# Experts on one core: two weight tiles of the second group in places of their own, and the routing transposes moved into its layers

**Profiler page.** One profiled execution on the slowest core, in us unless ns is written; L12 is line 12 of the kernel. 1 busy time (PEld: TensorE's weight loads), 2 busy tenths in 40 slices (PEclk: granted clock), 3 DMA queues, 4 the chain that ended last, 5 costly groups with the idle time before them and its releaser, 6 DMA issues. The chain is left out here.

```text
span 817.2 us, 13705 instructions
## 1 busy us (share of the span) xinstructions
PE 771.6 (94%) x5264; PEld 626.8 (77%) x5264; DVE 463.8 (57%) x956; ACT 315.2 (39%) x653; POOL 177.0 (22%) x112
## 2 busy tenths in 40 slices
PE   6879999999999999999999999999999999998776
PEld 2338878787877777899999999999899999984323
DVE  7997767766676766776544544443443353445223
ACT  7966565656665756342211211211111121133212
POOL 6774345434553350010100100100010000000000
PEclk9999999999999999999999999999999999999997
DMA  6899444246226301610100100010000017681999
GB/s 199 250 342 337 186 157 149 77 146 213 77 106 202 108 18 53 192 41 1 39 1 1 39 2 1 0 39 1 1 1 0 1 52 256 214 304 33 353 352 318
DMA packets 52480, 99.26 MB, mean 121 GB/s; under 512 B 6208, under 2 KB 22336, under 8 KB 50368
## 3 DMA queue, kind: packets, MB, share of 16 engines
q1 hardware_dynamic: 52416, 98.39, 36.1%
HBM read 82.97 MB, written 15.41 MB: 120 GB/s over the span
## 5 line engine op out<-in xcount | busy, mean ns | idle before, releaser
L988 ACT ACTIVATE g_hi<-g 128x384 fp32r<-128x384 f32 x96 | 50.5, 526 | 302.9 <-DVE g L953 302.9
L949 DVE TENSOR_SCALAR neg<-h,alpha 128x384 f32<-128x384 f32 x96 | 59.3, 618 | 181.6 <-PE h L914 181.2
L820 ACT ACTIVATE prob<-prob,nmax 128x576 f32<-128x576 f32 x128 | 98.9, 773 | 94.9 <-DVE nmax L770 94.8
L770 DVE CUSTOM_DVE_ANT_0 prob<-scores,bias 128x576 f32<-128x576 f32 x128 | 91.6, 753 | 67.7 <-PE scores L698 53.8
L914 PE MATMUL h<-x_hi,w_in_hi 128*128 128x384 f32 x384 | 129.7, 338 | 0.0
L914 PE MATMUL h<-x_hi,w_in_lo 128*128 128x384 f32 x384 | 129.0, 336 | 0.0
L914 PE MATMUL h<-x_lo,w_in_hi 128*128 128x384 f32 x384 | 129.0, 336 | 0.0
L929 PE MATMUL y<-w_out_hi,g_hi 128*128 128x512 f32 x288 | 112.5, 391 | 0.0
L929 PE MATMUL y<-w_out_hi,g_lo 128*128 128x512 f32 x288 | 112.1, 389 | 0.0
L929 PE MATMUL y<-w_out_lo,g_hi 128*128 128x512 f32 x288 | 112.1, 389 | 0.0
L698 PE MATMUL scores<-k_hi,q_st 128*128 128x288 f32 x336 | 97.0, 312 | 3.3 <-DVE nmax L770 2.2
(11 more groups left out here) (151 smaller groups left out, 1227.9 us busy)
## 6 DMA issues: line engine op xcount, KB each, us to landing
expert_weights<-moe_w_dram SPq DMA_DIRECT2D x24, 1024.0 KB, 7.9
qk_raw<-qk_dram SPq DMA_DIRECT2D x16, 1184.0 KB, 5.7
expert_weights<-moe_w_dram SPq DMA_DIRECT2D x16, 512.0 KB, 9.2
bias_rows<-out_sb SPq DMA_DIRECT2D x24, 288.0 KB, 4.3
v<-v_dram SPq DMA_DIRECT2D x16, 320.0 KB, 2.9
bias<-bias_rows SPq DMA_DIRECT2D x16, 288.0 KB, 3.3
x_raw<-inverses SPq DMA_DIRECT2D x12, 384.0 KB, 5.1
out_dram<-xx SPq DMA_DIRECT2D x18, 256.0 KB, 3.7
```

Of the source, the lines that this page charges most:

```text
L770: dve.tensor_tensor_reduce(out=self.prob_of(s).rearrange("p (a b) -> p a b", a=2), in0=self.scores[n % 2][:, :, 0:HALF], in1=ak.bias[:, s] ...
L820: act.activation(self.prob_of(s), self.prob_of(s), ACT.Exp, bias=self.nmax[:, k:k + 1], scale=-1.0, accum_out=keep.total[:, u % 2, col:col ...
L949: dve.tensor_scalar(self.neg[n % 2][:], bank, 0.0, keep.alpha[:, f:f + 1], ALU.min, ALU.mult).then_inc(self.neg_made, 1)
L988: act.activation(self.g_hi[n % 3][:], self.g[n % 2][:], ACT.Copy).then_inc(self.g_hi_made, 1)
```

**Starting point.**

| | before |
|---|---|
| device time, median of 3 runs | 820.01 us (818.77 to 820.04) |
| profiled execution, its own time | 818.93 us |
| its span | 817.2 us |
| TensorE matmul busy | 771.6 us (94%) |
| VectorE busy | 463.8 us (57%) |
| ScalarE busy | 315.2 us (39%) |
| mean DMA rate over the span | 121 GB/s |

**Task.**

```python
def _moe2_ref(x, phi, w1, w2):          # x: 2304 x 512, 8 experts, 4 slots each, F = 1024
    logits = x @ phi                    # 2304 x 32
    d = softmax over the tokens of logits
    slot_input = (d.T @ x).reshape(E, S_per_e, D)
    for e in range(E):
        h = np.maximum(slot_input[e] @ w1[e], 0.0)
        slot_out[e] = h @ w2[e]
    slot_out = slot_out.reshape(n_slots, D)
    c = softmax over the slots of logits
    return (c @ slot_out).astype(np.float32)
```

**Modification.**

- Two new places of 1 MB hold tiles 0 and 1 of the second group. The first lies over x_hi and the first part of x_lo, which the MLP is done with, and the second over the later spread_hi, spread_lo and pick. SyncE issues both loads at the beginning of the experts' stage without a wait.
- Every later tile n of the second group goes into place n - 2 of the sixteen, not into place n, and waits for that place.
- Since c's high and low parts and the spread slots now lie where the two tiles were, they are written only after the first half of the second group's first layer. The first group's pick_slots, which followed the first group's layers, now follows the matmuls of the second half. The six chunks of c are transposed in pairs: after the matmuls of the first half, after those of the second, and among those of the last layers' first column half. ScalarE and VectorE take their parts in that order.
- late_xt moves to x_lo's place, and two short rows of the token softmax move to inv_rows.

```diff
@@ Kept
-        self.x_hi = sb("x_hi", [P, D_TILES, MLP_CHUNK], F32R)
-        self.x_lo = sb("x_lo", [P, D_TILES, MLP_CHUNK], F32R)
+        with ExitStack() as split:
+            self.x_hi, self.x_lo = (split.enter_context(nc.sbuf_tensor(name, [P, D_TILES, MLP_CHUNK], F32R))
+                                    for name in ("x_hi", "x_lo"))
+        self.early_tile, self.late_xt = sb("early_tile", [P, ABREAST, 512]), sb("late_xt", [P, 2 * 512])
...
+def expert_place(g, k, i):
+
+    n = 4 * k + i
+    if g == 0:
+        return k, i
+    return divmod(n - EARLY_TILES, 4) if n >= EARLY_TILES else None
+
+
+def expert_tile(weights, g, k, i):
+
+    if expert_place(g, k, i) is None:
+        return weights["early"][4 * k + i][:]
+    k, i = expert_place(g, k, i)
     order = {1: OUT_LOW_AT, 2: IN_HIGH_AT, 3: OUT_HIGH_AT}
     return weights[i][:, order[i][k] if i in order else k]
...
@@ experts: memory
+        with ExitStack() as early:
+            second_early = early.enter_context(nc.sbuf_tensor("second_early", [P, ABREAST, 512], F32))
+        weights = {**weights, "early": (mk.early_tile, second_early)}
+        spread_hi, spread_lo = (sb(name, [P, D_MODEL], F32R) for name in ("spread_hi", "spread_lo"))
+        pick = sb("pick", [P, groups, 2, 3 * SLOTS], F32R)
...
@@ experts: SyncE
                 for n in range(4, 4 * groups):
                     for i in range(4):
-                        sp.wait_ge(weights_used, used_after(n - 4, i))
+                        freed = expert_place(1, n - 4, i)
+                        if freed is not None:
+                            sp.wait_ge(weights_used, used_after(*freed))
                         load_expert_tile(sp, mk, weights, w1, w2, n // 4, n % 4, i)
@@ experts: TensorE
+                def turn_c(c):
+                    if c == 0:
+                        pe.wait_ge(c_made, 2)
+                    when(pe, c_lo_made, c - 1)
+                    for t in range(in_chunk):
+                        last = pe.transpose(c_bank[c % 2][0:3 * SLOTS, P * t:P * t + P],
+                                            c_rep[c][:, 3 * SLOTS * t:3 * SLOTS * (t + 1)], ident)
+                    last.then_inc(c_turned, 1)
+
                 def first_layers(g):
                     for half in range(halves):
...
                             last.then_inc(weights_used, 1)
+                        if g == 1:
+                            if half == 1:
+                                pe.wait_ge(pick_made, 1)
+                                pe.wait_ge(y_lo_made, 1)
+                                pick_slots(0, slice(0, D_MODEL), 0)
+                            turn_c(2 * half)
+                            turn_c(2 * half + 1)
                         pe.wait_ge(h_relu, halves * g + half + 1)
...
-                pe.wait_ge(pick_made, 1)
                 first_layers(0)
                 for half in range(halves):
                     second_layers(half)
-                pe.wait_ge(y_lo_made, 1)
-                pick_slots(0, slice(0, D_MODEL), 0)
-
-                pe.wait_ge(c_made, 2)
-                for c in range(chunks):
-                    when(pe, c_lo_made, c - 1)
-                    for t in range(in_chunk):
-                        last = pe.transpose(c_bank[c % 2][0:3 * SLOTS, P * t:P * t + P],
-                                            c_rep[c][:, 3 * SLOTS * t:3 * SLOTS * (t + 1)], ident)
-                    last.then_inc(c_turned, 1)
                 first_layers(1)
                 pe.wait_ge(ht_moved, 2 * halves)
                 for i in range(4):
                     last_layers(0, i)
+                    if i in (1, 2):
+                        turn_c(i + 3)
                 pe.wait_ge(first_slots_made, 1)
                 pick_slots(1, slice(0, 256), 1)
@@ experts: VectorE
-                for c in range(chunks):
+                def c_low(c):
                     at = c_split[c][SLOTS:2 * SLOTS, :]
                     dve.wait_ge(c_hi_made, c + 1)
                     dve.tensor_tensor(at, c_bank[c % 2][SLOTS:2 * SLOTS, 0:MLP_CHUNK], at.bitcast(F32),
                                       ALU.subtract).then_inc(c_lo_made, 1)
+
+                take_low(0, slice(0, D_MODEL), 0)
+                c_low(0)
+                c_low(1)
                 take_hidden(2)
+                c_low(2)
+                c_low(3)
                 take_hidden(3)
+                c_low(4)
+                c_low(5)
@@ experts: ScalarE
-                act.activation(pick[:].rearrange("p g a s -> p (g a s)"), consts[:, P + SLOTS:CONST_COLS],
-                               ACT.Copy).then_inc(pick_made, 1)
...
-                take_layers(0)
+                take_layer(0)
+                take_layer(1)
+                take_layer(2)
+                act.activation(pick[:].rearrange("p g a s -> p (g a s)"), consts[:, P + SLOTS:CONST_COLS],
+                               ACT.Copy).then_inc(pick_made, 1)
                 take_high(0, slice(0, D_MODEL), 3)
+                c_high(0)
+                c_high(1)
+                take_layer(3)
                 act.wait_ge(picked, 1)
                 act.activation(slots, gather_bank[0:3 * SLOTS, :], ACT.Copy).then_inc(first_slots_made, 1)
-                for c in range(chunks):
-                    act.wait_ge(c_turned, c + 1)
-                    act.activation(c_split[c], c_bank[c % 2][0:3 * SLOTS, 0:MLP_CHUNK],
-                                   ACT.Copy).then_inc(c_hi_made, 1)
-                take_layers(1)
+                for c in range(2, chunks):
+                    c_high(c)
```

More of the change, by code:

```diff
@@ L80 @@
 PIECES = ((0, 1), (2, 3), (4,))
-SPARE = 2208
+SPARE = 672
+EARLY_TILES = 2
 def when(eng, sem, value):
@@ L124, in __init__ @@
         self.inv_stored = [sem(f"inv_stored{k}") for k in range(2)]
+        self.early_in = [sem(f"early_in{i}") for i in range(EARLY_TILES)]
         self.experts_in = [[sem(f"experts_in{k}_{i}") for i in range(4)] for k in range(4)]
@@ L238, in place_expert_weights, with expert_arrival @@
     return ctx.enter_context(nc.sbuf_tensor(f"{name}{i}", [P, 4, ABREAST, 512], F32))
-def expert_tile(weights, i, k):
+def expert_place(g, k, i):
[7 more added lines that the diff above has]
+    k, i = expert_place(g, k, i)
     order = {1: OUT_LOW_AT, 2: IN_HIGH_AT, 3: OUT_HIGH_AT}
     return weights[i][:, order[i][k] if i in order else k]
+def expert_arrival(keep, g, k, i):
+    if expert_place(g, k, i) is None:
+        return keep.early_in[4 * k + i]
+    k, i = expert_place(g, k, i)
+    return keep.experts_in[k][i]
 def load_expert_tile(sp, keep, weights, w1, w2, g, k, i):
     of_group = slice(ABREAST * g, ABREAST * (g + 1))
-    place = expert_tile(weights, i, k)
+    place, arrived = expert_tile(weights, g, k, i), expert_arrival(keep, g, k, i)
     if k >= 2 and g == EXPERTS // ABREAST - 1:
@@ L256, in load_expert_tile @@
             sp.dma_start(place[:, :, 256 * f:256 * (f + 1)],
-                         source.rearrange("e p f -> p e f")).then_inc(keep.experts_in[k][i], 16)
+                         source.rearrange("e p f -> p e f")).then_inc(arrived, 16)
         return
@@ L263, in load_expert_tile @@
         source = w2[of_group, row:row + P, :]
-    sp.dma_start(place, source.rearrange("e p f -> p e f")).then_inc(keep.experts_in[k][i], 16)
+    sp.dma_start(place, source.rearrange("e p f -> p e f")).then_inc(arrived, 16)
 class AttentionInputs:
@@ L1036, in experts @@
         x2, phi, consts = mk.scratch, mk.phi, mk.consts
+        with ExitStack() as early:
[3 more added lines that the diff above has]
+        pick = sb("pick", [P, groups, 2, 3 * SLOTS], F32R)
+        sb("under_early", [P, ABREAST * 512 - 2 * D_MODEL - groups * 2 * 3 * SLOTS])
         neg_logits = sb("neg_logits", [P, PACKS * P])
@@ L1039, in experts @@
         dcol = sb("dcol", [P, 16])
-        row = sb("row", [1, 3 * P + 3 * SLOTS])
+        row = sb("row", [1, P + 3 * SLOTS])
         strip_weights = sb("strip_weights", [P, SLOTS])
         ccol = sb("ccol", [P, 4, tiles])
+        late_xt = mk.late_xt[:]
         c_split = [x[0:3 * SLOTS, kt] for x in (mk.x_hi, mk.x_lo) for kt in range(d_tiles)][:chunks]
@@ L1054, in experts @@
             "p (t s) -> p t s", s=SLOTS) for k in range(2))
[L1055 to L1058, removed]
         sb("spare", [P, SPARE // 4])
@@ L1073, in experts @@
         gather_bank, out_bank = bank[4], bank[0:4]
-        weights_in = mk.experts_in
         weights_used = sem("weights_used")
@@ L1105, in experts @@
         halves_of_x2 = x2[:].rearrange("p t (a d) -> p (t a) d", a=2)
+        less_row, terms_row = (rows[0:1, :] for rows in mk.inv_rows)
         def pack_tiles(c):
@@ L1191, in first_layers @@
                         for kt in range(d_tiles):
-                            pe.wait_ge(weights_in[half][kt], 16 * (g + 1))
+                            early = expert_place(g, half, kt) is None
+                            pe.wait_ge(expert_arrival(mk, g, half, kt), 16 if early else 16 * (g + 1))
```

(33 more changed lines are left out.)

**Predicted.** The stretch behind the MLP was taken as bound by the transfers of the second group's weights. Removing 2.10 MB at 388 GB/s gave -5.4 us, early transfers counted as nothing, tail unchanged: likeliest 814.5 us, range 812.8 to 816.6.

**Outcome.** The edit saved 0.60% of the run time.

| | before | changed |
|---|---|---|
| device time, median of 9 runs each | 819.92 us (816.01 to 820.84) | 814.34 us (812.79 to 818.79) |
| ratio to before | 1 | 0.9940, 95% interval 0.9920 to 0.9959 |
| profiled execution, its own time / span | 818.93 / 817.2 us | 814.32 / 812.5 us |

The change made the kernel faster by 0.6%, 5.6 us by the medians. Run again beside the kernel before it gave 814.53 us against 819.35 us, a ratio of 0.9946 (0.9929 to 0.9963).

The account below looks back on a forecast made before the run.

Parts of the forecast that it names:

- The main cause: Second group's weight stream: two of sixteen 1.05 MB tiles leave it and go out when the experts' stage begins, before anything is freed.
- The size: Second group's weight stream: 2.10 MB removed at 388 GB/s, 5.4 us.
- The early transfers cost nothing: Beginning of the experts' stage: the two early tiles travel in rings that stand still; nothing counted for them.
- TensorE in time for the tiles: Last layers, first column: TensorE starts them at about 782.5, barely in time for the fourth tile, landing near 786.5.
- the first pair of transposes: Second group's first layer: moved transposes of the routing weights take 1.46 us for six.
- The step that did not hold: Last layers, second column: TensorE waits for tiles anyway, so a microsecond lost earlier is made good there.
- the tail: From the last load's landing to the end of the span: keeps its length, 13.25 us.
- some tenths: Sum of the forecast: some tenths of a us either way for the granted clock and the stores.
- The other side: Later picks and splits leave TensorE in gaps, clock at half from about 776 us, about 822 us; chance of slower 0.04.

**Why the prediction was right.**

**The main cause.** Two of the second group's sixteen 1.05 MB weight tiles no longer queue in the stream that can start only when the first group's first tile is used up; they travel earlier, while the DMA rings stand still. Shown by one added wait: with the same places and the same order of work, but the two loads held back until the first place is freed, the kernel took 819.14 us, as the kernel before (ratio 1.0002), against 814.3 us for the change. It is neither the places nor the new order of the transposes, but the moment of the two transfers. The new order alone, with all sixteen tiles in the stream, took 819.3 us; the old order with the two tiles left out of the stream took 815.77 us.

**The size.** The forecast was 5.4 us, the 2.10 MB of the two tiles at the 388 GB/s that whole tiles showed. Between the changed kernel and the one with the two loads held back, the fourth tile of the last layers' first column comes 5.3 us sooner, counted from the start of the first layer; against the new order with no early tile it is 5.1 us. The medians gave 5.6 us. The profiled executions of both these kernels had a granted clock of 0.50 from 796 to 804 us, in the second column, as the changed kernel's had from 789 to 799, so they lost clock in the same place. The Trainium skill ("HBM Reference", Specifications (TRN2)) has about 358 GB/s per core with both cores of a pair at work and about 425 GB/s for one alone; this kernel runs on one core and its stream showed 388 GB/s with whole tiles and 348 GB/s with half tiles, both below the figure for one core.

**The early transfers cost nothing** in these traces. From 733 to 739 us the rings went from 2 to 308 GB/s, and TensorE was busy for all 6.00 us both before and after. From the stage's first transpose to its first expert matmul took 23.9 us in either kernel (726.94 to 750.86, and 726.62 to 750.54).

**TensorE in time for the tiles.** The forecast had the last layers start at about 782.5 and TensorE barely in time for the first column's fourth tile. They started at 779.36, and TensorE waited 1.5 us for that tile. Of these 3.1 us, 2.1 lie ahead of the second group: TensorE was through the first group at 767.50 and not at 769.57, mainly because the first group's first half took 3.69 us at full clock in place of 5.38. The forecast had taken the slower figure over from the kernel before. The other 1.1 us lie in the second group itself (11.9 us, forecast 12.9), 0.7 of them in the first pair of transposes: it took 0.79 us on the path, against 1.46 in the forecast. In the second profiled execution of the changed kernel, in which that first half took 6.58 us, the last layers began at 782.62, as forecast. The error was harmless in both.

**The step that did not hold** in the profiled execution is that TensorE waits for tiles in the second column of the last layers, and with it that the tail behind the last landing keeps its 13.25 us. TensorE waited for no tile in the second column there. After the idle time at 783 to 787 us (0.54 of 2 us busy, then 1.37 of 2) its granted clock went from 1.00 to 0.50, that is from 2.4 to 1.2 GHz, the tiles took 1.87 us in place of 1.11 us, and it was through at 800.98. The last tile had landed at 796.6, 4.4 us sooner, and the tail behind that landing was 15.9 us. In the second profiled execution TensorE waited for the last tile, which landed at 799.09, and the tail was 13.1 us: there the step held. The forecast counted "some tenths" for the clock. Filling that idle time with five matmuls that nobody reads gave 812.15 us (6 runs) against 814.53 us (12 runs) for the changed kernel on the same chip, and in the profiled one the clock was at 1.00 from 789 to 799 us and the last tile's landing was the last thing waited for. So the clock in this stretch is worth 2.4 us by the medians, though from six runs only. By the Trainium skill ("TensorE: Matmul & The Clock Gate", Part 1) the low clock is the default state and activity releases it. The trace agrees on the fall, which came behind idle time; on the release it shows TensorE busy for all 10.00 us from 789 to 799 and the clock still at 0.50, rising only after 799 (0.63 from 799 to 801, 1.00 from 801 to 803).

That the sum came out all the same is in part luck. Between the two profiled executions the last tile landed 7.4 us sooner (803.95 to 796.6) and not 5.4, and the tail grew by 2.7 us (13.25 to 15.9). Against the forecast the one is 2 us better and the other 2.7 us worse, and they nearly cancel: the spans differ by 4.7 us. With the new order but all sixteen tiles in the stream the last tile landed at 801.8; so the two tiles account for 5.2 of the 7.4 us, and the other 2.1 us are a stream that ran late in the kernel before, 0.8 of them because its first place was freed later (752.54 against 751.71). The kernel before paid for the clock as well, only elsewhere: its first group's first half took 5.38 us at a granted clock of 0.74, and 3.69 us in the changed kernel's execution. A second profiled execution of the changed kernel lost 2.9 us there and had full clock in the second column, and its span was 812.2 us against 812.5 us. Where the clock is lost differs by execution; what decides it was not tested.

**Stream or TensorE at the end.** Each sets the end in some executions. With the changed kernel's last two tiles not loaded at all, the kernel took 815.54 us (ratio to before 0.9955), no less than with them. In its profiled execution, though, the time from the start of the experts' stage to the end was 83.0 us against 85.9 us, behind a stage that began 2.7 us later; whether a shorter stream still gives something is therefore open. With the clock kept up, it is the stream again that ends last.

**The other side** in the forecast was that the new order would leave TensorE in gaps, with its clock at half from 776 us on, and 822 us. In one of the two profiled executions the gaps and the half clock came, but only from 787 us on and for 12 us. They cost little, since the slower matmuls mostly took up time in which TensorE would otherwise have waited for tiles.

**What stays open**, beside what decides where the clock falls, is whether the new order adds to the gain. The old order with the two tiles left out of the stream took 815.77 us (ratio 0.9947, 0.9925 to 0.9969), within the uncertainty of the changed kernel's 0.9940. Its TensorE came to the last layers 7 us later than the changed kernel's and then found all tiles there, so the order moves idle time; that it buys time was not shown. The new order is needed in any case, since the early tiles lie where the transposed weights and the picks are written later.

**What to carry to other kernels.**

When a stream of loads ends last and can't start before something is freed, ask what part of it could travel earlier: the gain is that part's bytes at the stream's own rate (here 5.1 to 5.3 us of 5.4 forecast), if the rings stand still at that earlier time. Then look at what ends last once the stream is shorter; if it is TensorE in a stretch with short waits, its granted clock belongs in the sum. Test a suspected clock loss by filling the waits with matmuls nobody reads, and compare it over several runs, since one execution shows only one of the places where the clock can fall. For the same reason, check where in the span two executions part before a difference is put down to an edit.

**What the runs showed of the hardware.**

- TensorE's clock fell in one of several places by execution. The same 32 matmuls of the first group's first half took 3.69, 5.38 or 6.58 us (in the changed kernel, the kernel before and the changed kernel again), at a granted clock of 1.00, 0.74 and 0.52 from 752 to 757 us. The changed kernel came to equal spans with the loss there or in the second column.
- Five idle matmuls, which took under 2.5 us together in waits that were there anyway, went with a kernel 2.4 us faster by the medians (6 runs against 12).
- The stream ran at 388 GB/s with whole tiles (1 MB loads in pieces of 2 KB) and at 348 GB/s with half tiles (512 KB loads in pieces of 1 KB), at DMA shares of 1.04 and 1.10. Which of the two sizes makes the difference was not separated.
